# VectorE turns an expert's gathered rows in 32 by 32 squares, with three smaller moves beside it

**Trace summary.** One profiled execution on the slowest core, in us unless ns is written; L12 is line 12 of the kernel. 1 busy time (PEld: TensorE's weight loads), 2 busy tenths in 40 slices (PEclk: granted clock), 3 DMA queues, 4 the chain that ended last, 5 costly groups with the idle time before them and its releaser, 6 DMA issues.

```text
span 1034.6 us, 21072 instructions
## 1 busy us (share of the span) xinstructions
PE 993.2 (96%) x6546; PEld 865.2 (84%) x6547; DVE 556.9 (54%) x1142; ACT 400.5 (39%) x707; POOL 440.3 (43%) x351
## 2 busy tenths in 40 slices
PE   4999999999999999999999999999969999999994
PEld 3888888888889899898898998998857888888883
DVE  4888888888846436336345353362542522656221
ACT  3777777777721111211111211112343435335320
POOL 5876877777302102112012012044474754848400
PEclk9999999999999999999999999999998999999998
DMA  7676467772353320110300200065485444543100
GB/s 253 227 241 227 155 208 235 243 241 83 99 180 107 112 61 1 52 41 1 92 0 31 61 0 31 1 221 176 145 319 161 139 152 142 171 139 125 41 12 20
DMA packets 58958, 127.92 MB, mean 124 GB/s; under 512 B 10654, under 2 KB 23070, under 8 KB 58272
## 3 DMA queue, kind: packets, MB, share of 16 engines
q1 hardware_dynamic: 43216, 80.35, 24.7%
q0 software_dynamic: 12960, 41.97, 11.2%
q10 hardware_dynamic: 2736, 5.00, 1.6%
HBM read 110.42 MB, written 18.19 MB: 124 GB/s over the span
## 4 chain that ended last, share of the span: by engine, by line
PE 87%; DVE 2%; issue 2%; DMA 2%; SPq 1%; ACT 1%; POOL 0%; DVEq 0%; ACTq 0%; POOLq 0%
PE psum L786 20%; PE psum L794 18%; PE psum L915 11%; PE psum L939 11%; PE psum L698 8%; PE psum L730 8%; PE psum L712 7%; PE psum L928 2%; PE psum L859 1%; DMA w_raw<-w_experts 1%; PE psum L904 1%; PE psum L851 1%; DMA routed<-pad_rows 0%; SPq L419 0%; DVE g L1290 0%
## 5 line engine op out<-in xcount | busy, mean ns | idle before, releaser
L620 POOL TENSOR_TENSOR w_sb<-w_raw,w_sb 128x1024 f32 (+1 forms) x64 | 151.2, 2393 | 31.8 <-DVE g_lo L1295 12.9
L1290 DVE TENSOR_TENSOR g<-psum,tanh 128x384 f32<-128x384 f32 x96 | 53.4, 557 | 205.2 <-ACT tanh L1049 205.2
L1049 ACT ACTIVATE tanh<-psum 128x384 f32<-128x384 f32 x96 | 47.2, 492 | 280.3 <-PE psum L786 280.3
L786 PE MATMUL psum<-x_hi,win_hi 128*128 128x384 f32 x384 | 132.4, 345 | 0.0
L786 PE MATMUL psum<-x_hi,win_lo 128*128 128x384 f32 x384 | 129.2, 336 | 0.0
L786 PE MATMUL psum<-x_lo,win_hi 128*128 128x384 f32 x384 | 128.9, 336 | 0.0
L915 PE MATMUL psum<-w_sb,xt_hi 128*128 (+1 forms) x368 | 119.7, 407 | 5.1 <-DVE xt_lo L1397 3.1
L991 ACT ACTIVATE prob<-psum,negmax 128x576 f32<-128x576 f32 x144 | 101.2, 740 | 56.2 <-DVE negmax L1202 56.2
L939 PE MATMUL psum<-w_sb,ht_hi 128*128 (+1 forms) x368 | 117.0, 399 | 5.4 <-DVE ht_lo L1403 5.4
L1219 DVE SCALAR_TENSOR_TENSOR prob<-psum,thr,prob 128x576 f32<-128x576 f32 x144 | 111.9, 815 | 13.1 <-ACT prob L991 5.3
L698 PE MATMUL psum<-klo,qst 128*128 128x288 f32 x320 | 102.1, 338 | 16.3 <-DVE qst L1254 12.6
(11 more groups left out here) (162 smaller groups left out, 1817.3 us busy)
## 6 DMA issues: line engine op xcount, KB each, us to landing
w_raw<-w_experts SPq DMA_DIRECT2D x64, 512.0 KB, 4.1
raw<-qk SPq DMA_DIRECT2D x16, 640.0 KB, 4.4
khi<-qk POOLq DMA_DIRECT2D x16, 640.0 KB, 7.0
qst<-qk POOLq DMA_DIRECT2D x16, 576.0 KB, 8.5
xr<-routed ACTq DMA_DIRECT2D x19, 257.0 KB, 4.1
raw<-q_packed SPq DMA_DIRECT2D x16, 288.0 KB, 6.2
x_t<-xpair SPq DMA_DIRECT2D x16, 288.0 KB, 2.2
x_lo<-x_t SPq DMA_DIRECT2D x12, 384.0 KB, 4.6
```

The source lines that it names most:

```text
L620: pool.tensor_tensor(w_sb[:, columns(o + EW, CH)], raw_part[:, n * CH:n * CH + CH], w_sb[:, columns(o, CH)], ALU.subtract).then_inc(wlo_re ...
L786: last = pe.matmul(hps[f % 2], w[:, o:o + P], x[:, c, :], start=c == 0 and n == 0, stop=c == DC - 1 and n == 2)
```

**Timings so far.**

| what | value |
|---|---|
| time, median of 3 runs | 1036.4 us (1035.36 to 1038.52) |
| the profiled execution's own time | 1036.21 us |
| its span | 1034.6 us |
| TensorE matmuls busy | 993.2 us, 96% of the span |
| VectorE busy | 556.9 us, 54% |
| ScalarE busy | 400.5 us, 39% |
| GpSimd busy | 440.3 us, 43% |
| DMA | 127.92 MB, mean 124 GB/s |

**Computes.**

```python
def _moe2_ref(x, w_gate, w_output_gate, w1, w2):
    logits = x @ w_gate
    e_idx = np.argmax(logits, axis=1)
    probs = softmax(logits)                       # with 1e-9 in the sum
    gate_w = probs[np.arange(N), e_idx]
    eom = sigmoid(x @ w_output_gate)
    for e in range(8):
        mask = e_idx == e
        h = np.maximum(x[mask] @ w1[e], 0.0)      # 512 -> 1024
        ye = h @ w2[e]                            # 1024 -> 512
        out[mask] = gate_w[mask, None] * eom[mask, e, None] * ye

def reference(...):
    # 4 x 8 heads, 576 positions, 64 wide; scores under max - tau are dropped before the softmax
    x = attention(q, k, v, tau).transpose(0, 2, 1, 3).reshape(2304, 512)
    h = x @ w_in; x = (h - np.tanh(h)) @ w_out    # 512 -> 2048 -> 512
    return _moe2_ref(x, ...)                      # float32 throughout
```

**Modification.** In slots 4 and later, the gathered rows are transposed by VectorE in 16 instructions, each of which turns four 32 by 32 squares into PSUM, in place of four TensorE transposes. The copy of the two extra columns (`capture`) becomes a maximum over one value. Padding stores of experts 3 to 7 go from the sync queue to GpSimd's, ahead of GpSimd's first `split_lo` of expert 1, so that the raw weights follow the rows on the sync queue. The transposes of slot 1's rows go into slot 0's hidden layer, and ScalarE takes `h_hi_part(2)` ahead of the copies of raw weights `w_high(2, 0)`.

```diff
--- before.py
+++ after.py
@@ -232,7 +232,7 @@
         all_stored = sem("all_stored")
         xr_loaded, xt_done, xthi_ready, xtlo_ready, meta_ready = sems("xr_loaded", 2), sem("xt_done"), sem("xthi_ready"), sem("xtlo_ready"), sem("meta_ready")
         h3_done, relu_ready, ht_done, hthi_ready, htlo_ready, y3_done = sem("h3_done"), sem("relu_ready"), sem("ht_done"), sem("hthi_ready"), sem("htlo_ready"), sem("y3_done")
-        y3_half = sem("y3_half")
+        y3_half, turn_step = sem("y3_half"), sem("turn_step")
         ytok_ready, yout_ready, y_stored = sem("ytok_ready"), sem("yout_ready"), sems("y_stored", 2)
         scatter_step = sem("scatter_step")
 
@@ -431,8 +431,6 @@
             sp.wait_ge(meta_ready, 2)
             sp.wait_ge(xt_done, 2)
             load_rows(sp, 3, 1)
-            for e in range(FIRST_PADS, E):
-                pad(e)
             load_raw(1, 1, w2_raw, None)
             with sp.Fori(2, E) as e:
                 load_raw(e, 0, w1_raw, 0)
@@ -642,6 +640,10 @@
             in_pause(FC - 1, 1, 3)
             pool.wait_ge(early_stored, 16 * EARLY)
             scatter_rows(BLOCKS - 1)
+            pool.wait_ge(pads_known, 1)
+            for e in range(FIRST_PADS, E):
+                r = pool.value_load(table[0:1, T_PAD + e:T_PAD + e + 1], min_val=0, max_val=E * REGION - P)
+                pool.dma_start(routed[bass.ds(r, P), :], pad_rows[:, :]).then_inc(pads_stored[1], 16)
             pool.wait_ge(table_ready, 2)
             split_lo(1, 1, 0)
             split_lo(1, 1, 1)
@@ -842,6 +844,7 @@
 
                 logits(BLOCKS - 1, 1)
                 logits(BLOCKS - 1, 2)
+                transpose_x(1, 1)
 
             def transpose_y(k, j, into=tps, alone=False):
 
@@ -951,7 +954,6 @@
             tokens_block(BLOCKS - 1, 1, False, closing=True)
 
             expert_hidden(0, {(0, 1): lambda: transpose_y(BLOCKS - 1, 2, tails[2], True), (0, DC - 1): last_logits})
-            transpose_x(1, 1)
             transpose_h(0)
             ranks(BLOCKS - 1)
             pe.wait_ge(lg_read, BLOCKS)
@@ -971,8 +973,6 @@
                     i = 2 * j + 4 - s
                     with pe.If(used > i):
                         expert_hidden(i)
-                    with pe.If(used > i + 1):
-                        transpose_x(i + 1, 1 - s)
                     with pe.If(used > i - 1):
                         expert_down(i - 1, 1 - s)
                     with pe.If(used > i):
@@ -1158,8 +1158,8 @@
 
             relus(0, (0,))
             choice_exponential(BLOCKS - 1)
+            x_hi_part(1)
             relus(0, (1,))
-            x_hi_part(1)
             gate_exponential(BLOCKS - 1)
             h_hi_part(0)
             second_high(0)
@@ -1176,10 +1176,10 @@
             x_hi_part(3)
             next_rows(5, 1)
             second_high(1)
+            h_hi_part(2)
             w_high(1, 0)
+            w_high(1, 1)
             w_high(2, 0)
-            h_hi_part(2)
-            w_high(1, 1)
             with act.Fori(0, (SLOTS - 3) // 2) as j:
                 for s in (1, 0):
                     i = 2 * j + 4 - s
@@ -1385,12 +1385,24 @@
             with dve.Fori(1, BLOCKS - 1) as k:
                 tokens_block(k, False)
             tokens_block(BLOCKS - 1, False, True)
+            def turn_x(i, s):
+
+                dve.wait_ge(xr_loaded[s], 8 * (i - s) + 16)
+                dve.wait_ge(xtlo_ready, i)
+                dve.sem_inc(turn_step, 1)
+                for n in range(P // 32):
+                    t = slice(n * 32, n * 32 + 32)
+                    blocks = xr[s][t, 0:D].rearrange("p (c q x) -> p c q x", c=DC, x=32)
+                    for q in range(P // 32):
+                        last = dve.transpose(x3[q * 32:q * 32 + 32, :].rearrange("p (c t) -> p c t", c=DC)[:, :, t], blocks[:, :, q, :])
+                last.then_inc(xt_done, 1)
+
             def capture(i, s):
 
                 dve.wait_ge(xr_loaded[s % 2], 8 * (i - s % 2) + 16)
                 if not isinstance(i, int) or i >= 4:
                     dve.wait_ge(yout_ready, i - 3)
-                dve.tensor_copy(meta[s][:, :], xr[s % 2][:, D:D + 2]).then_inc(meta_ready, 1)
+                dve.tensor_reduce(meta[s][:, :], xr[s % 2][:, D:D + 2].unsqueeze(2), AX.X, ALU.max).then_inc(meta_ready, 1)
 
             def x_lo_part(i):
                 dve.wait_ge(xthi_ready, i + 1)
@@ -1472,6 +1484,7 @@
             def tile(i, s):
 
                 with dve.If(used > i + 1):
+                    turn_x(i + 1, (s + 1) % 2)
                     capture(i + 1, (s + 1) % 4)
                     x_lo_part(i + 1)
                 with dve.If(used > i - 1):
```

**Predicted.** The prediction took TensorE, never idle in the loop of slots, to bound the kernel: 1036.4 - 8.4 (transposes) - 6.5 (gaps) - 3.5 (slow stretch) - 0.5 (slot 1) = 1017.5 us, range 1010 to 1028.

**Outcome.** New time over old: 0.9833, so faster.

| kernel | median | runs | ratio to before, 95% interval |
|---|---|---|---|
| before, in the runs beside it | 1035.88 us | 1035.1 to 1038.52 | |
| changed | 1019.04 us | 1016.86 to 1021.13 | 0.9833 [0.9808, 0.9858] |

The change makes the kernel 16.8 us faster. The profiled execution is the shortest of the four, 1016.86 us with a span of 1015.3 us, against 1036.21 and 1034.6 before. The other three took 1.1 to 4.3 us more and were not traced, so stretches of the two traces add up to 19.3 us and not to the 16.8 of the medians.

A forecast was written before the change was run, and what follows sets the result against it.

The forecast's parts named there:

- The transposes leave the time: Loop of slots: moving TensorE's four row transposes, 0.44 us a slot, to VectorE takes off 19 x 0.44 = 8.4 us.
- VectorE can carry sixteen turns: VectorE in each slot: sixteen turns cost an estimated 3 to 5 us, against 3.7 us idle before its subtraction.
- The order of ScalarE and the maximum close most of both gaps: Loop's start: TensorE's waits of 4.38 us for ht_lo and 3.12 for xt_lo mostly go, about 6.5 of 7.5 us.
- The slow stretch: TensorE behind the gaps, slot 4's hidden layer and the output product ahead: without the gaps, 3.5 us come back.
- Slot 1's earlier transposes: TensorE, slot 1's rows: transposing them earlier gives some 0.5 us.
- The pads only delay GpSimd's first subtractions: GpSimd: moving the pads delays its first subtractions by a few us, which their slack should take.
- The rival, turns held while GpSimd subtracts: VectorE's turns held, some 3 us of TensorE idle and slow clock per affected slot: about 1055 us; chance of slower 0.08.

**Why the prediction was right, and which of its terms missed.**

The forecast was 1017.5 us from four terms: 8.4 us for TensorE's transposes of the rows, 6.5 us for two gaps at the start of the experts' loop, 3.5 us for the slow stretch behind them, 0.5 us for slot 1's transposes. Measured were 1019.04 us, with a ratio to before of 0.9833 [0.9808, 0.9858]. Below, a turn is one of VectorE's sixteen transposes of a slot's rows.

**The main cause is the start of the experts' loop; the turns come second.** From the first matmul of slot 1's hidden layer to the end of slot 4's, the profiled executions take 57.3 us before and 45.9 us after. From there to the last scaling of an output they take 236.4 and 228.1 us. Moving the copy of slot 2's hidden layer ahead of the raw weights' copies on ScalarE, alone in the kernel before, took 9.2 us off the median. Undoing the turns in the changed kernel cost 6.7 us by the medians and 7.6 by the ratios. The maximum alone, in the kernel before, took off 3.7 us. Putting the copy back into the changed kernel split ten runs into two groups, around 4.5 and 16.7 us above the changed kernel's median.

- *The transposes leave the time, 19 x 0.44 = 8.4 us.* Right. Eighteen slots give 8.3 us in the trace, and with the turns undone the same stretch takes 236.4 us again.
- *VectorE can carry sixteen turns of 3 to 5 us.* Too low: a turn of 32x128 values takes 0.323 us, sixteen take 5.2 us. It is carried all the same, since xt_lo is wanted only after the output product of 5.5 us; VectorE's idle time ahead of it fell from 63.3 to 9.6 us for 17 slots.
- *The order of ScalarE and the maximum close most of both gaps, 6.5 of 7.5 us.* A little low: both gaps are gone, 7.5 us. What the prediction left open was which edit does it. The order alone closes the first gap, and all but 1.25 us of the second, because the copy then starts earlier and is held for 2.03 us instead of 9.47. The maximum alone closes the second gap and leaves 4.41 us of the first.
- *The slow stretch gives 3.5 us.* Under-sized. The output product of slot 2 went from 7.2 to 5.5 us and slot 4's hidden layer from 8.60 to 5.83 us, 4.5 us in all.
- *Slot 1's earlier transposes give 0.5 us.* Wrong in sign. TensorE came to the transposes' new place, behind the gate's logits, at 723.46 us before and 723.47 after; slot 1's hidden layer began at 728.45 us before and at 728.81 after, 0.4 us later. TensorE now waits 0.80 us for a ReLU that stands behind slot 1's copy on ScalarE. The same 0.80 us stands in all four traced kernels with this move. What the prediction left out is this change of order on ScalarE.
- *The pads only delay GpSimd's first subtractions, which their slack takes.* This step failed, for the DMA engines that the stores share with a load on the critical path were left out. From 738 to 740 us, while GpSimd's queue issues the last of the five stores, the DMA engines were busy all the time, against 4% before; the load of slot 2's rows, issued behind them on the sync queue, landed in 4.0 us instead of 2.8, and TensorE waits 0.94 us for it. With the pads alone put back on the sync queue that wait is gone, the time from the first matmul of slot 1's hidden layer to the last scaling falls from 274.0 to 273.1 us, and the median is 1016.70 us, a difference too small to be settled by the times. No wait of TensorE behind it goes back to GpSimd's later subtractions.
- *The rival, turns held while GpSimd subtracts, 1055 us.* The turns are not held: the 304 of them took 0.314 to 0.333 us each, with and without GpSimd at work. But something near to it was there. With the turns ahead of it, the column copy is what gets held at the wrong time. The turns alone gave only 5.5 us, with six waits for xt_lo; and with the copy back in the changed kernel five runs of ten took 1033.7 us or more, all of the gain lost. The turns pay in full only with the maximum, which is worth 3.7 us by itself.

By the two traces the terms come to 8.8 us for the transposes of 19 slots, 7.5 for the gaps and 4.5 for the slow stretch, less 0.4 for slot 1's transposes and 1.1 for the pads: 19.3 us, where the forecast had 18.9; the medians differ by 16.8, since the traced execution of the changed kernel is the shortest of its four. Two terms were about 1 us too small, and two small losses of together 1.5 us stood in place of a gain of 0.5. That these nearly cancel is luck; the two large causes, the start of the loop and the transposes, were foreseen as they came.

The parts alone give 9.2 + 3.7 + 5.5 = 18.4 us by the medians, 16.2 by the ratios, for 16.8 and 17.3 together with the two small losses. That they nearly add up hides two effects: order and maximum close the same second gap, so that together they give less than their sum, and the turns need the maximum, so that together these give more.

The Trainium skill has a rule for the copy. "SBUF — State Buffer", section "SBUF: two separate sides", describes the port pair that VectorE and GpSimd share as an exclusive lock, which the instruction that starts first holds to its end while the other engine blocks. "VectorE: DVE Perf Modes", section "Mode 2×_2P — use both read ports for one tensor", counts an fp32 `tensor_copy` within SBUF among the instructions that take both read ports. This case's traces agree that the copy is blocked: held copies of two values per partition end within 0.1 us of the end of a GpSimd instruction. They show more than one instruction's worth, though. The copy of 9.47 us began 0.06 us ahead of four subtractions, while GpSimd's scatter was still running, and ended with the fourth; others, as the copy of 2.03 us, ended with the one subtraction in which they had begun. What decides between these, no run shows. The maximum of the same columns took 0.15 us with GpSimd at work, and that it and the turns (an even 0.323 us) escape is shown by these times alone.

**What to carry to other kernels.**

On engines that run in order, look at a wait's releaser and then at what stands ahead of that releaser in its own program: one moved line gave 9.2 us here, more than the 6.7 us that the turns gave by taking work off TensorE. Before work is put on VectorE beside a busy GpSimd, look for instructions whose longest time is many times their shortest, as with the copy of 0.16 and 9.6 us; a reduction over one value does the same move and was not held here. Ask of a held instruction how much later it may end before the critical path feels it: in the kernel before four of five holds of 9.5 us cost nothing, with 0.3 us to spare, and slots shorter by 0.46 us turned such holds into waits. A store moved to an idle queue still shares the DMA engines with the load that the critical path waits for, 0.94 us here.

**What was not expected of the hardware.**

A gap on TensorE costs more than its length. After idling 4.38 us and through an output product at a granted clock of 0.78, then idling 3.12 us and through a hidden layer at 0.65, TensorE was back at 1.00 from 785.77 us on. The granted clock was 0.54 in the first 3.65 us of this output product and 0.50 in the first 5.2 us of this hidden layer; 0.50 is 1.2 GHz, the lower of the two levels. A gap of 1.54 us before slot 3's hidden layer in the kernel before, and of 1.52 us in the changed one, left the clock at 1.00, and so did the gap of 1.25 us before slot 4's hidden layer with the turns alone. The windows of the kernel before (length, then busy us and instructions of PE, PEld, DVE, ACT and POOL; granted clock, DMA share, GB/s):

```profile
754.00:761.50 7.50, 6.30 (x28) 4.95 (x28) 0.13 (x1) 5.97 (x6) 6.43 (x3) 1.00 1.03 413
765.85:773.50 7.65, 7.65 (x29) 6.22 (x30) 7.08 (x2) 1.09 (x3) 7.54 (x4) 0.78 0.70 218
777.17:785.77 8.60, 8.60 (x26) 6.83 (x27) 1.85 (x4) 5.47 (x7) 5.86 (x4) 0.65 0.46 144
785.77:792.00 6.23, 6.23 (x33) 5.19 (x32) 1.01 (x3) 1.09 (x2) 4.58 (x2) 1.00 0.83 248
```

The two gaps of 7.5 us cost 12.0 us with the 4.5 us of slow matmuls behind them.
